# First expert's transposes by gather group, third level of the second routing round beside that expert, last rows by copy

**Profile.** The page is one execution under the profiler, slowest core; times in us unless marked ns, Lnnn a source line. Parts: engine busy times, 40 slices in busy tenths (PEclk is TensorE's granted clock), DMA queues, the critical chain, the costliest instruction groups (busy, mean ns, idle before and its releaser), DMA issues.

```text
span 916.0 us, 18575 instructions
## 1 busy us (share of the span) xinstructions
PE 850.5 (93%) x6801; PEld 770.5 (84%) x6801; DVE 501.2 (55%) x1733; ACT 413.9 (45%) x1178; POOL 433.5 (47%) x442
## 2 busy tenths in 40 slices
PE   3788999999999999999999999967989999999995
PEld 2677888889898989888898998954978888999994
DVE  4856657666566566666665642346776766311111
ACT  5866555455444444554544422113343434555531
POOL 5588433323333233333233222204858687899741
PEclk9999999999999999999999999976999999999998
DMA  6344111111110101111110001005435454555501
GB/s 197 120 143 140 36 58 35 35 42 35 41 36 18 58 19 35 59 36 36 41 36 24 1 2 40 1 24 186 161 124 181 126 177 141 182 191 201 164 27 34
DMA packets 35497, 74.31 MB, mean 81 GB/s; under 512 B 4816, under 2 KB 5072, under 8 KB 35408
## 3 DMA queue, kind: packets, MB, share of 16 engines
q1 hardware_dynamic: 31088, 62.76, 21.1%
q0 software_dynamic: 3072, 9.44, 3.2%
q10 hardware_dynamic: 1248, 0.93, 0.3%
HBM read 63.68 MB, written 9.44 MB: 80 GB/s over the span
## 4 chain that ended last, share of the span: by engine, by line
PE 80%; DVE 11%; issue 2%; ACT 2%; POOL 2%; DMA 1%; ACTq 0%; SPq 0%; DVEq 0%; POOLq 0%
PE bank L591 20%; PE bank L578 20%; PE bank L706 10%; PE bank L723 9%; PE bank L557 6%; PE bank L546 4%; PE bank L533 3%; PE bank L630 3%; DVE reach L972 2%; PE bank L606 1%; PE bank L687 1%; DVE hot L1020 1%; DVE prob L898 1%; DMA w_raw<-moe_w_out 1%; DVE prob L886 1%
## 5 line engine op out<-in xcount | busy, mean ns | idle before, releaser
L1084 POOL TENSOR_TENSOR h_lo<-hid,h_hi 128x256 fp32r<-128x256 f32 x144 | 106.3, 738 | 317.0 <-ACT h_hi L781 316.9
L781 ACT ACTIVATE h_hi<-hid 128x256 fp32r<-128x256 f32 x144 | 60.0, 417 | 262.5 <-PE bank L591 251.9
L1056 POOL TENSOR_TENSOR w_lo<-ew_stage,w_hi 128x512 fp32r<-128x512 f32 x126 | 158.5, 1287 | 23.1 <-ACT w_hi L818 22.6
L919 DVE TENSOR_SCALAR hid<-bank,alpha 128x256 f32<-128x256 f32 x144 | 69.4, 482 | 148.1 <-PE bank L578 145.9
L591 PE MATMUL bank<-wo_hi,h_hi 128*128 128x512 f32 x288 | 114.2, 397 | 0.0
L591 PE MATMUL bank<-wo_hi,h_lo 128*128 128x512 f32 x288 | 113.5, 394 | 0.0
L591 PE MATMUL bank<-wo_lo,h_hi 128*128 128x512 f32 x288 | 112.7, 391 | 0.0
L578 PE MATMUL bank<-x_hi,wi_hi 128*128 128x256 f32 x576 | 94.7, 287 | 0.0
L578 PE MATMUL bank<-x_hi,wi_lo 128*128 128x256 f32 x576 | 92.7, 283 | 0.0
L578 PE MATMUL bank<-x_lo,wi_hi 128*128 128x256 f32 x576 | 92.7, 283 | 0.0
L578 PEld LDWEIGHTS bank<-x_hi,wi_hi 128*128 128x128 f32 x576 | 84.9, 190 | 7.9
(11 more groups left out here) (146 smaller groups left out, 1945.5 us busy)
## 6 DMA issues: line engine op xcount, KB each, us to landing
ew_stage<-moe_w SPq DMA_DIRECT2D x64, 512.0 KB, 3.7
raw<-qkv SPq DMA_DIRECT2D x40, 384.0 KB, 3.0
y_rows<-w_raw SPq DMA_DIRECT2D x18, 256.0 KB, 2.0
w_raw<-moe_w_in SPq DMA_DIRECT2D x16, 256.0 KB, 3.3
w_raw<-moe_w_out SPq DMA_DIRECT2D x16, 256.0 KB, 2.8
bias<-c_bias ACTq DMA_DIRECT2D x1, 768.0 KB, 6.2
xg<-y_rows,tok_idx POOLq DMA_INDIRECT x24
result<-o_row,tok_idx POOLq DMA_INDIRECT x24, 4.0
```

The source lines that it names most:

```text
L781: s.activation(h_hi[:, n % 2, :], hid[:, n % 2, :], ACT.Copy).then_inc(h_hi_done, 1)
L919: step(v.tensor_scalar(hid[:, k, :], h, 0.0, alpha[:, f:f + 1], ALU.min, ALU.mult))
L1056: eng.tensor_sub(half_of(w1_lo, w2_lo, n, h), ew_stage[:, n % NSTAGE, h * D:(h + 1) * D], half_of(w1_hi, w2_hi, n, h)).then_inc(signal, 1)
L1084: g.tensor_sub(h_lo[:, n % 2, :], hid[:, n % 2, :], h_hi[:, n % 2, :]).then_inc(h_lo_done, 1)
```

**Old kernel.**

| quantity | value |
|---|---|
| median of 3 runs | 920.79 us (918.49 to 921.63) |
| the profiled execution, its own time | 918.47 us |
| its span in the profile | 916.0 us |
| TensorE matmul busy | 850.5 us (93%) |
| VectorE, ScalarE, GpSimd busy | 501.2, 413.9, 433.5 us (55%, 45%, 47%) |
| mean granted TensorE clock | 0.976 |
| dense part ends, first expert's transposes start, last scatter is issued | about 600, 636, 909 us |

**Computes.**

```python
attn_out = _attn_ref(q, k, v)                          # softmax over a causal window of 128
x = attn_out.transpose(0, 2, 1, 3).reshape(2304, 512)
h = x @ w_in
x = (maximum(h, 0) + alpha * minimum(h, 0)) @ w_out

logits = x @ w_gate                                    # [2304, 8]
for idx in argsort(-logits.flatten()):                 # greedy, capacity 288 per expert
    tok, e = idx // 8, idx % 8
    if assigned[tok] < 0 and counts[e] < 288:
        assigned[tok] = e; counts[e] += 1
for e in range(8):
    mask = assigned == e
    out[mask] = maximum(x[mask] @ w1[e], 0) @ w2[e]
```

**Modification.**

`LEAD` falls from 20 to 15. Each gather of the first expert has a semaphore of its own (`d_first`), and its four transposes wait for that gather alone: the loops change places, groups outside and column blocks inside, each block in a bank of its own. The weight load that waited for all three gathers waits for the three semaphores. For the last expert, the transposes of the first output group wait for the copy of each column block by itself rather than for all four, and the third group takes bank 4 instead of bank 0. The other experts' gathers count from one lower.

```diff
--- before.py
+++ after.py
@@ -36,7 +36,7 @@
 
 WAIT_LABEL, WAIT_REACH, WAIT_FULL, WAIT_HOT, WAIT_TOKENS = 5, 3, 1, 6, 2
 PACE = 4
-LEAD, LANDING = 20, 16
+LEAD, LANDING = 15, 16
 WARM, KEEP_WARM = 10, 2
 NE = 3
 W_LEAD = 10
@@ -314,7 +314,7 @@
                     put("out", k)
                     rows += [(k, g) for g in range(SG)]
         for g, (k, i) in enumerate(rows):
-            write_rows(k, i, g % 2)
+            write_rows(k, i, (0, 1, 4)[g])
 
     ready("gather", 0)
     for _ in range(LEAD):
@@ -455,6 +455,7 @@
         gated, lg_kept, tall_act, tall_dve = (sem(n) for n in ("gated", "lg_kept", "tall_act", "tall_dve"))
 
         d_gather = [sem(f"d_gather{k}") for k in range(2)]
+        d_first = [sem(f"d_first{k}") for k in range(SG)]
         d_scatter = [sem(f"d_scatter{k}") for k in range(SG)]
         d_ew = [sem(f"d_ew{k}") for k in range(NSTAGE)]
         r_reach, r_count, r_full, r_next = (sem(n) for n in ("r_reach", "r_count", "r_full", "r_next"))
@@ -665,10 +666,20 @@
                     for _ in range(more[0]):
                         t.matmul(bank[5][:, :], ones[:, :], hot[:, :, :].rearrange("p t s -> p (t s)")[:, :512], start=True,
                                  stop=True)
+                elif stage == "turn_x" and k == 0:
+                    if more[0]:
+                        return
+                    for g in range(SG):
+                        t.wait_ge(d_first[g], 16)
+                        for d in range(DT):
+                            done = t.transpose(bank[2 + d][:, g * SLOTS:(g + 1) * SLOTS], xg[:, k, g, d * P:(d + 1) * P],
+                                               ident[:SLOTS, :SLOTS])
+                            if g == SG - 1:
+                                done.then_inc(x_turned, 1)
                 elif stage == "turn_x":
                     d, b, freed = more
                     if d == 0:
-                        t.wait_ge(d_gather[k % 2], 16 * SG * (k // 2 + 1))
+                        t.wait_ge(d_gather[k % 2], 16 * SG * ((k + 1) // 2))
                     if freed:
                         t.wait_ge(bank_freed_by[freed[0]], freed[1])
                     for g in range(SG):
@@ -680,10 +691,9 @@
                     t.wait_ge(bank_freed_by[freed[0]], freed[1])
                     if k < E - 1:
                         t.wait_ge(oT_kept, DT * (k + 1))
-                    else:
-                        t.wait_ge(oT_kept, DT * k + DT // 2)
-                        t.wait_ge(oT_last, DT // 2)
                     for o in range(DT):
+                        if k == E - 1 and g == 0:
+                            t.wait_ge(*((oT_last, o // 2 + 1) if o % 2 else (oT_kept, DT * k + o // 2 + 1)))
                         done = t.transpose(bank[b][:SLOTS, o * P:(o + 1) * P], oT[:, o, g * SLOTS:(g + 1) * SLOTS],
                                            ident[:, :])
                     done.then_inc(o_turned, 1)
@@ -1092,7 +1102,7 @@
                         g.indirect_dma_start(
                             out=xg[:, k % 2, i, :], out_offset=None, in_=y_dram,
                             in_offset=bass.IndirectOffsetOnAxis(ap=tok_idx[:, k, i:i + 1], axis=0),
-                            bounds_check=N - 1).then_inc(d_gather[k % 2], 16)
+                            bounds_check=N - 1).then_inc(d_gather[k % 2] if k else d_first[i], 16)
                 elif stage == "split_e" and split_on_dve(2 * k + more[0] + 1) == split_on_dve(2 * k + more[0]):
                     low_part(g, k, more[0], ew_lo_pool)
                 elif stage == "out_rows":
@@ -1158,7 +1168,8 @@
                     n = k
                     k1, j = n // PIECES, ORDER[n % PIECES]
                     if n == HELD:
-                        d.wait_ge(d_gather[0], 16 * SG)
+                        for g in range(SG):
+                            d.wait_ge(d_first[g], 16)
                     e = bass.ds(number[k1], 1)
                     dst = ew_stage[:, n % NSTAGE, :]
                     if n >= NSTAGE:
```

**After the run.** Change in run time: +0.58%.

The changed kernel is slower: 925.16 us median of 7 runs (922.50 to 928.63) against 920.25 us of the kernel before beside it, ratio 1.0058 with a 95% interval of 1.0031 to 1.0084. The profiled execution took 923.25 us, its span is 921.5 us.

The account below looks back on a forecast made before the run. TensorE was taken as the bound: a serial chain of routing levels before the first expert, nearly always busy after. Gains of 0.9 us at the head and 0.3 at the tail sum to 1.2, giving 919.5 us, range 917.0 to 921.5.

Parts of the forecast that it names:

- the sum of the two ends: Head and tail gains added: 1.2 us, 0.13%, forecast as no measurable change, with chance 0.70 of staying within 0.3%.
- remove some of TensorE's later stalls: Routing after the start: the five-step shift might also cut later TensorE stalls, giving 917.5 us; chance of faster 0.23.
- only if nothing later waits longer: After the first expert starts: the condition for a microsecond saved ahead of that start to reach the end.
- the transposes start 1.69 us sooner: Before the first expert: second routing round's third level no longer precedes the transposes, which can start 1.69 us sooner.
- ScalarE's first copy: First expert's transposes: the first copy comes behind the ninth of twelve, put at 1.5 us, against 0.72 us before.
- the bunched copies: First expert's start: no column block finishes before the last group, so ScalarE's later first copy gives back about 0.8 us.
- the forecast net of +0.9 us at the head: Up to the first expert's start: earlier transposes less later copies and the moved count, 0.9 us gained, bounds 0.3 to 1.6.
- The tail: Last expert: three of the first group's four transposes run before the last copy, saving 0.3 us towards the scatters.

**Why the prediction was wrong.**

The prediction was no measurable change, 919.5 us, with a net gain of 1.2 us at the two ends. The kernel took 925.16 us, 0.58% more.

**The main cause.** Lowering `LEAD` from 20 to 15 does not only take one level out of the start. It makes every later step of the routing list come five steps later against the expert work on all engines. In the new order the small VectorE operations of routing stand ahead of what TensorE waits for, and TensorE's idle time over the first four experts grew from 11.09 to 14.55 us; its waits for the low parts of the experts' tokens went from 2.2 to 5.2 us, and those for `hot`, the tiles with which routing turns chosen tokens into row indices, from 0.9 to 3.3 us (both between 630 and 805 us). This is shown: `LEAD` 15 alone in the kernel before took 925.10 us (ratio 1.0059), and the kernel before with its own start and only the lag took 924.92 us (1.0055), with idle time of 15.17 and 14.96 us and the same two waits grown alike. With the list held during the three turns at the second expert's start, so that it lags by three steps more, the changed kernel took 920.61 us (1.0007), with idle time of 10.68 us and the two waits back at 2.5 and 0.9 us. So the order that the lag makes costs the time, and not the lag itself. Which of the moved pairs costs how much was not tried one by one.

**The step that failed** is the sum of the two ends, head and tail, as if the order between them stood still. What the five-step shift does to the later stalls was put at nothing in it; it stood beside it only as an upside, that it might "remove some of TensorE's later stalls". The sum needed a third term, TensorE's waits for VectorE beside the first four experts, and the trace puts it at +3.46 us of idle time, more than the 1.2 us of forecast gains and more than the 2.0 us by which the first product and the scatters did come sooner. The prediction did name the condition, that a microsecond saved reaches the end "only if nothing later waits longer", but put no row beside it. The kernel before already waited 0.98 and 1.02 us behind VectorE at the second expert's start, so the place was there to be seen.

**The second expert's start.** The wait of 2.28 us there is the largest, but it is not the whole loss. With the 0.50 us ahead of it, it makes 2.78 us against 2.00 before, and 1.74 with the hold. ScalarE had made the high part of the third column block by 673.66 us and that of the last by 674.62, and VectorE began their low parts only at 675.59, behind the eleven small operations with which the third routing round names its winner. The Trainium skill's page TensorE: Matmul & The Clock Gate says in its table at the head that VectorE's queue is strictly first in, first out; this trace agrees, by the 1.93 us from 673.66 to 675.59 in which low parts that were ready stood behind these operations. A little over half of the new idle time, 1.88 of 3.46 us, lies later, between the first copies of the first expert's and the fourth expert's outputs.

**The head.** The prediction let the transposes start 1.69 us sooner and put ScalarE's first copy 1.5 us behind the first of them; both were nearly right, with 1.96 and 1.68 us. Of the 0.8 us that the bunched copies were to give back the first product lost 0.31 (it stood 2.14 us behind the first transpose instead of 1.83), so it began 1.65 us sooner. That gain is all of `LEAD`: with `LEAD` 15 alone the first product stood 9.74 us behind the indices, with the transposes by group as well 10.06. But the forecast net of +0.9 us at the head did not last. It was gone by the first down product (the product with an expert's second matrix), which came 1.73 us later than before (646.87 - 625.33 = 21.54 us against 645.75 - 625.94 = 19.81). This is not the main cause: with `LEAD` 15 alone it came at 20.24 us, and in the kernel with its own start and only the lag at 19.71, no later than before, with the loss nearly whole. The trace suggests two reasons; neither was tried by itself. ScalarE, after:

```profile
639.92 1.15 ACT L828 ACTIVATE w_hi<-ew_stage 128x512 fp32r<-128x512 f32 x2 [0.93 <-DMA ew_stage<-moe_w]
640.98 0.39 ACT L849 ACTIVATE e_hi<-bank 128x288 fp32r<-128x288 f32 x1
641.73 2.44 ACT L828 ACTIVATE w_hi<-ew_stage 128x512 fp32r<-128x512 f32 x4 [0.35 <-DMA ew_stage<-moe_w]
644.07 0.39 ACT L849 ACTIVATE e_hi<-bank 128x288 fp32r<-128x288 f32 x1
```

Work that starts sooner meets weight loads that do not (the first that waits for the gathers is issued 8.82 us behind the indices here and was at 7.35 before): the second block's high part stands behind weight copies that wait for DMA. VectorE's next level stands behind that block, and TensorE, which is to count that level, waits for VectorE:

```profile
645.94 0.36 PE L631 MATMUL bank<-chosen,reach 128*128 128x8 bf16 x8 [1.30 <-DVE reach L982]
```

The second reason is the clock, which came to full in the 2 us from 640 (mean 0.59 there), where in the trace before it did so in the 2 us from 638 (0.61); with the 0.61 us between the profiles that is 2.6 us later.

**The tail** was right: 0.3 us forecast, 0.39 measured from the start of the last copy to the first scatter.

**The clock's share.** Over all runs the mean granted clock is 0.967 for the changed kernel and 0.969 for the one before, and with `LEAD` 15 alone in the kernel before it is 0.969 too, while the loss is as large. A straight line of time against mean clock through the 35 runs of the kernel before gives an estimate of what is left at equal clock: the runs lie 5.3 us above it on average with `LEAD` 15 alone, 4.3 with only the lag, 3.9 with the whole change, and 0.1 below it with the list held; single runs scatter around it by 1 to 2 us. So a lower clock is no needed part of the loss. The fall to half clock at the second expert's start is none either: the profiled execution with the list held has it too, and took 918.13 us. The profiled executions of the changed kernel and the one before stand further apart in clock (0.965 against 0.976) than the kernels do on average, so their traces show too large a share of it. The Trainium skill's page TensorE: Matmul & The Clock Gate says in Part 1, What you observe, that the moment at which the clock rises varies from run to run. No run here shows that moment twice for one kernel; they show only that the mean clock varies, from 0.961 to 0.975 among the 35 runs of the kernel before.

**What stays open.** With `LEAD` 20 the new transposes and tail took 923.16 us, 1.0024 (1.0002 to 1.0047), though the tail saves 0.39 us and the idle time is that of before. Its mean clock is lower (0.966), and by the same line only 0.8 us of its extra time is left at equal clock, so most of it goes with the clock. Its first product came 12.07 us behind the indices instead of 11.71, and its first down product at 22.11 instead of 19.81. Why the clock is lower there the runs do not tell.

**What to carry to other kernels.**

A number that says how far one list runs ahead of another moves every later pair of neighbours, not only the first. Before changing it, list where the in-order engines then put the small operations of one list ahead of what the busiest engine waits for from the other, and count idle time by stage before and after. A gain at the start of a phase is only worth what the next arrival, here the weights, lets through.

**What the runs showed of the hardware.**

A short pause of TensorE was followed by half clock in one trace and not in another. At the second expert's start the kernel before waited 0.98 and 1.02 us and kept full clock; the changed kernel with the list held waited less there, 0.75 and 0.99 us, and stood at 0.50 in the 2 us from 676. Over 35 runs of one kernel the mean granted clock lay between 0.961 and 0.975, and the times between 917.01 and 925.32 us, the slower runs mostly at the lower clock. A single profile is then no measure of what the clock takes; the means over the runs were needed.
